# Masks of units 10 to 23 added by VectorE instead of TensorE

**Trace summary.** How to read it: one execution, slowest core, us unless ns; L and a number is a source line. 1 busy time by engine, 2 the same in 40 slices (tenths; PEclk the granted TensorE clock), 3 DMA queues, 4 the chain that set the end, 5 groups by cost and what they waited for, 6 DMA issues and landing times.

```text
span 525.7 us, 10133 instructions
## 1 busy us (share of the span) xinstructions
PE 507.4 (97%) x4279; PEld 460.0 (88%) x4281; DVE 271.1 (52%) x507; ACT 228.4 (43%) x401; POOL 97.6 (19%) x67
## 2 busy tenths in 40 slices
PE   7879899999999999999999999999999999999996
PEld 3668789889989989889999899898998989989995
DVE  5988368565755515576226726156261462806260
ACT  3788625567544745473016552314223036224221
POOL 1677813028200550304005000000000000000000
PEclk9999999999999999999999999999999999999999
DMA  8995334004400100202004000200002000020002
GB/s 271 323 272 146 117 123 143 1 19 150 134 2 1 46 24 1 80 2 81 1 1 153 24 1 0 81 2 0 1 1 99 2 2 0 1 82 0 1 8 93
DMA packets 14285, 32.73 MB, mean 62 GB/s; under 512 B 1696, under 2 KB 2080, under 8 KB 14240
## 3 DMA queue, kind: packets, MB, share of 16 engines
q1 hardware_dynamic: 13952, 31.79, 19.7%
q10 hardware_dynamic: 288, 0.30, 0.2%
HBM read 27.36 MB, written 4.72 MB: 61 GB/s over the span
## 4 chain that ended last, share of the span: by engine, by line
PE 89%; DVE 4%; DMA 2%; POOL 2%; ACT 1%; issue 1%; DVEq 0%
PE psum L916 27%; PE psum L918 26%; PE psum L917 26%; PE psum L908 2%; PE psum L895 2%; PE psum L882 2%; DMA vv<-v_dram 2%; PE psum L1002 2%; PE psum L946 1%; DVE probs L681 1%; DVE rowmax L677 1%; PE psum L875 1%; DMA near<-near_dram 1%; POOL z_lo L456 1%; POOL probs L445 1%
## 5 line engine op out<-in xcount | busy, mean ns | idle before, releaser
L916 PE MATMUL psum<-w_tok_hi,z_hi 128*128 128x288 f32 x288 | 87.3, 303 | 2.3 <-POOL z_lo L456 1.1
L917 PE MATMUL psum<-w_tok_lo,z_hi 128*128 128x288 f32 x288 | 84.8, 294 | 0.0
L918 PE MATMUL psum<-w_tok_hi,z_lo 128*128 128x288 f32 x288 | 84.8, 294 | 0.0
L916 PEld LDWEIGHTS psum<-w_tok_hi,z_hi 128*128 128x128 f32 x288 | 54.0, 188 | 3.9 <-issue 1.4
L917 PEld LDWEIGHTS psum<-w_tok_lo,z_hi 128*128 128x128 f32 x288 | 54.1, 188 | 0.0
L918 PEld LDWEIGHTS psum<-w_tok_hi,z_lo 128*128 128x128 f32 x288 | 54.0, 188 | 0.0
L456 POOL TENSOR_TENSOR z_lo<-trig,z_hi 128x1152 fp32r<-128x1152 f32 (+2 forms) x13 | 32.2, 2478 | 60.0 <-ACT z_hi L534 59.9
L743 DVE TENSOR_TENSOR xT<-psum,xT 128x288 f32<-128x288 f32 x32 | 14.5, 456 | 53.5 <-PE psum L918 53.5
L916 PE MATMUL psum<-u_hi,w_ch_hi 128*128 128x288 f32 x128 | 37.8, 295 | 1.2 <-DVE u_lo L754 1.2
L916 PE MATMUL psum<-w_sp_hi,vn_hi 128*128 128x288 f32 x128 | 38.5, 301 | 0.0
L917 PE MATMUL psum<-w_sp_lo,vn_hi 128*128 128x288 f32 x128 | 37.7, 295 | 0.0
(11 more groups left out here) (147 smaller groups left out, 1220.9 us busy)
## 6 DMA issues: line engine op xcount, KB each, us to landing
qk<-qk_dram SPq DMA_DIRECT2D x24, 416.0 KB, 4.8
vv<-v_dram SPq DMA_DIRECT2D x24, 288.0 KB, 4.3
stage<-w_dram SPq DMA_DIRECT2D x20, 256.0 KB, 3.0
out_dram<-result SPq DMA_DIRECT2D x16, 256.0 KB, 2.0
stage<-w_dram SPq DMA_DIRECT2D x14, 288.0 KB, 6.3
out_dram<-result SPq DMA_DIRECT2D x4, 128.0 KB, 2.3
bias<-w_dram SPq DMA_DIRECT2D x1, 288.0 KB, 2.7
near<-near_dram ACTq DMA_DIRECT2D x1, 224.0 KB, 4.1
```

Source lines behind the costliest of these rows:

```text
L916: nc.tensor.matmul(out, sh, mh, start=(first and i == 0), stop=False)
L917: nc.tensor.matmul(out, sh, ml, start=False, stop=False)
L918: last = nc.tensor.matmul(out, sl, mh, start=False, stop=(final and i == len(steps) - 1))
```

**Timings so far.**

- device time, median of three: 527.79 us (527.23 to 531.8)
- span of the profiled execution: 525.7 us, clock of TensorE 0.999
- TensorE busy: 507.4 us (97%)
- VectorE busy: 271.1 us (52%)
- ScalarE busy: 228.4 us (43%)
- GpSimd busy: 97.6 us (19%)
- mask products, all 24 units (96 instructions): 7.7 us busy
- chain that ended last: TensorE 89%, VectorE 4%

**Task.**

```python
scores = scale * np.matmul(q, k.transpose(0, 1, 3, 2))
pos = np.arange(S)
rel = pos[:, None] - pos[None, :]
mask_plain = (rel >= 0) & (rel < window)                                # window = 32
mask_dil = (rel >= 0) & (rel < window * dilation) & (rel % dilation == 0)   # dilation = 4
masks = np.stack([mask_plain if h < H // 2 else mask_dil for h in range(H)], axis=0)
scores = np.where(masks[None, :, :, :], scores, -1000000000.0)
scores = scores - np.max(scores, axis=-1, keepdims=True)
attn = np.exp(scores)
attn = attn / (np.sum(attn, axis=-1, keepdims=True) + 1e-09)
x = attn @ v                       # heads side by side: (B, S, 512)
...
theta = x @ w_theta                # z = x*cos(theta), x*sin(theta)
u = x + w_tok_r @ (x * cos) + w_tok_i @ (x * sin)
o = u + relu(u @ w_ch)
...                                # a second layer with w_in, w_spatial, w_out
```

**Patch.** From unit 10 on TensorE writes no mask; each score product starts its own sum. VectorE reads the scores out of PSUM, adds the bf16 mask and writes f32 to `probs` in SBUF. The maximum is taken from there and subtracted in place. The banks are free for the next unit after the addition. The new first operation also has the wait for the place in `probs` (`probs_turned`).

```diff
+        def hides(i):
+            first = MASK_AT[i % GB]
+            return near[:, P + first * TK:P + first * TK + SW] if first < NEAR else mask[:, (first - NEAR) * TK:(first - NEAR) * TK + SW]
...
                 dve.wait_ge(scored, i + 1)
+                if i >= EARLY:
+                    dve.wait_ge(probs_turned, i - RP + 1)
+                    nc.vector.tensor_tensor(probs[:, i % RP].rearrange("q (e t) k -> q e (t k)", e=2), psum[:, at:at + 2, 0:SW],
+                                            hides(i)[:, None, :].to_broadcast([P, 2, SW]), ALU.add).then_inc(masked_ready, 1)
+                    dve.wait_ge(masked_ready, i - EARLY + 1)
+                    scores = mine
                 nc.vector.tensor_reduce(highest, scores, AX.X, ALU.max).then_inc(max_ready, 1)
                 dve.wait_ge(max_ready, i + 1)
-                if i >= RP:
+                if RP <= i < EARLY:
                     dve.wait_ge(probs_turned, i - RP + 1)
-                nc.vector.tensor_tensor(probs[:, i % RP].rearrange("q (e t) k -> q e t k", e=2), scores,
-                                        highest[:, :, :, None].to_broadcast([P, 2, UT, TK]), ALU.subtract).then_inc(centered_ready, 1)
+                nc.vector.tensor_tensor(mine, scores, highest[:, :, :, None].to_broadcast([P, 2, UT, TK]),
+                                        ALU.subtract).then_inc(centered_ready, 1)
...
-                if before is not None:
+                if before is not None and before >= EARLY:
+                    pe.wait_ge(masked_ready, before - EARLY + 1)
+                elif before is not None:
                     pe.wait_ge(centered_ready, before + 1)
                 if i == EARLY:
                     pe.wait_ge(u_ready, FRONT)
-                for c in range(PAIRS):
-                    for e in range(2):
-                        half = slice(e * D, (e + 1) * D)
-                        nc.tensor.matmul(psum[c * TQ:(c + 1) * TQ, at + e, 0:SW], near[half, e * D:(e + 1) * D], hides[half],
-                                         start=True, stop=False)
+                if i < EARLY:
+                    for c in range(PAIRS):
+                        for e in range(2):
+                            half = slice(e * D, (e + 1) * D)
+                            nc.tensor.matmul(psum[c * TQ:(c + 1) * TQ, at + e, 0:SW], near[half, e * D:(e + 1) * D], hides(i)[half],
+                                             start=True, stop=False)
...
-                                                    start=False, stop=(t == UT - 1))
+                                                    start=(i >= EARLY), stop=(i >= EARLY or t == UT - 1))
```

More of the change, by code:

```diff
@@ L184, in build @@
         weight_ready = {name: sem("ready_w_" + name) for name in COLS if pieces[name]}
+        masked_ready = sem("masked_ready")
         scored, max_ready, centered_ready, exp_ready, sum_ready, den_ready, rden_ready, probs_ready, probs_turned, probsT_ready = (
@@ L347, in bank @@
             return psum[:, bank_of[key][0], :]
-        def rows(s):
-            return P if s < FULL else TAIL
+        def hides(i):
+            first = MASK_AT[i % GB]
+            return near[:, P + first * TK:P + first * TK + SW] if first < NEAR else mask[:, (first - NEAR) * TK:(first - NEAR) * TK + SW]
         def tokens(n):
@@ L675, in center @@
                 highest = rowmax[:, i % 2, :].rearrange("q (e t) -> q e t", e=2)
+                mine = probs[:, i % RP].rearrange("q (e t) k -> q e t k", e=2)
                 dve.wait_ge(scored, i + 1)
+                if i >= EARLY:
[4 more added lines that the diff above has]
+                    scores = mine
                 nc.vector.tensor_reduce(highest, scores, AX.X, ALU.max).then_inc(max_ready, 1)
                 dve.wait_ge(max_ready, i + 1)
-                if i >= RP:
+                if RP <= i < EARLY:
                     dve.wait_ge(probs_turned, i - RP + 1)
-                nc.vector.tensor_tensor(probs[:, i % RP].rearrange("q (e t) k -> q e t k", e=2), scores,
-                                        highest[:, :, :, None].to_broadcast([P, 2, UT, TK]), ALU.subtract).then_inc(centered_ready, 1)
+                nc.vector.tensor_tensor(mine, scores, highest[:, :, :, None].to_broadcast([P, 2, UT, TK]),
+                                        ALU.subtract).then_inc(centered_ready, 1)
             def sums(t):
@@ L862, in score @@
                 keys = qk[:, slot, QW:QW + KW].rearrange("p (c k) -> p c k", c=PAIRS)
-                first = MASK_AT[i % GB]
                 if i == UNITS:
@@ L870, in score @@
                     pe.wait_ge(u_ready, FRONT)
-                hides = near[:, P + first * TK:P + first * TK + SW] if first < NEAR else mask[:, (first - NEAR) * TK:(first - NEAR) * TK + SW]
-                for c in range(PAIRS):
-                    for e in range(2):
-                        half = slice(e * D, (e + 1) * D)
-                        nc.tensor.matmul(psum[c * TQ:(c + 1) * TQ, at + e, 0:SW], near[half, e * D:(e + 1) * D], hides[half],
-                                         start=True, stop=False)
+                if i < EARLY:
[4 more added lines that the diff above has]
+                                             start=True, stop=False)
                 pe.wait_ge(qk_in[slot], 16 * (i // SLOTS + 1))
```

**After the run.** About level: a run takes 0.35% more time than it did.

| | before | after |
|---|---|---|
| device time, median of 21 runs each | 527.6 us | 529.56 us |
| range | 526.81 to 531.8 | 528.81 to 533.54 |
| ratio after / before | | 1.0035, 95% interval 1.0023 to 1.0048 |
| span of the profiled execution | 525.7 us | 528.7 us |

The change made the kernel slower by 0.35%, 1.9 us. I had forecast 1.9 us the other way.

What follows compares the result with a forecast made beforehand. TensorE was taken to set the time. Gains of 3.5 us and 1.2 us, 4.7 us in all, less a new wait of 2.8 us gave -1.9 us: 525.9 us predicted, range 523.7 to 528.6.

Steps and rivals of the forecast that it cites:

- a new wait of TensorE at two places: After units 15 and 21, theta products wait for VectorE's longer path to xs_lo: about 1.4 us, twice, 2.8 us.
- units 10 to 23 each spend 0.25 us of that chain on the mask products, 14 × 0.25 = 3.5 us: TensorE's mask products in units 10 to 23: dropping them was to save 0.25 us a unit, 3.5 us.
- The five pairs: Units 12/13, 14/15, 16/17, 20/21, 22/23: second unit no longer waits for the first's subtraction; about 0.25 us each, 1.2 us.
- xs_lo begin 6.9 us after: After units 15 and 21: two additions stretch the first unit's start to xs_lo from 5.33 to 6.9 us.
- theta 7.8 us after: After units 15 and 21: theta starts no sooner than 7.8 us, first xs_lo taking 0.93 us; TensorE there after about 6.5.
- Mostly it has room: VectorE, one more pass per unit like the 757 ns subtraction: it mostly has room, except after units 15 and 21.
- The rival of the prediction: Additions cost twice the subtraction and VectorE's delay reaches turns of pairs without x behind them: about 530 us; no chance given.

**Why the prediction was wrong.**

The change made the kernel 1.9 us slower (ratio 1.0035, 1.0023 to 1.0048) where 1.9 us faster was forecast. The forecast was a gain of TensorE (3.5 us from the mask products and 1.2 us from five pairs of units, 4.7 us) less a new wait of TensorE at two places (2.8 us). The wait is there and has its size. The gain is not.

**The main cause of the slowdown.** After units 15 and 21 (a unit is one of 24 pieces of the attention) VectorE's work for two units stands between the scores and the first `xs_lo`, the low part of the attention's result, and the theta products of TensorE wait for that. Before, VectorE and TensorE were ready for theta at the same time (the first xs_lo ended at 143.73 us, theta began at 143.88, right behind the mixing products). With one more pass a unit VectorE came later than TensorE: TensorE waited 2.9 us for xs_lo in two places (1.5 us the longest), and 1.5 us were lost from the last unit to theta each time. Moving that xs work ahead of the last unit, with the change otherwise whole, brought the kernel from 1.0035 to 0.9958 of before (0.9936 to 0.9979), while the same move in the kernel before gave 0.9994 (0.9971 to 1.0017). That was foreseen.

**The step that failed: "units 10 to 23 each spend 0.25 us of that chain on the mask products, 14 × 0.25 = 3.5 us".** The chain put 0.25 us on the mask products, but the work around them overlaps with them. Without them the distance from one unit's turn (the transposition of its result) to the next fell from 6.00 to 5.91 us, 0.09 us; for 14 units that makes about 1.3 us, not 3.5. With the mask products merely left out, and nothing put in their place, the whole kernel gained 1.7 us (0.9967, 0.9947 to 0.9987), 0.8 us by the spans of runs at full clock and 1.1 us in the trace. The Trainium skill, "TensorE: Matmul & The Clock Gate", section "Back-to-back issue gap", gives N / 2.4 + 2.5 ns as the gap of an isolated product at full clock, and says that at large N this is more than a stream of products takes; for 288 columns that is an estimate of 0.12 us if the four on their quadrants run together. The trace lies near it, and not near the chain's 0.25: the score products began 0.15 us sooner.

**The five pairs, forecast at 0.25 us more each.** The forecast was that in five pairs of units without mixing products between them TensorE waits for the subtraction, and no longer would. Only in one pair (12 and 13) had it stood idle, for 0.9 us; in the other four it had work until then, and the mask products began 0.90 us after the turn before them where they began 0.75 us after it elsewhere, 0.15 us later. From one unit's scores to the next all five took 2.50 us before and 2.40 with the mask products left out. In the kernel after they took 1.84, 2.70, 2.29, 3.10 and 2.29 us. So the early release gave 0.56 us in the first pair and 0.11 us in the third and the fifth, 0.8 us of the 1.2 forecast, and in the other two the turn waited for GpSimd's division (0.34 and 0.73 us, idle time of TensorE), so that they grew longer. The release matters in another way too: with the new pass and the old release every pair took 3.2 us, and the kernel 1.0073 of before.

**The account.** From the lag of one trace behind the other, unit 10 to unit 23: gains of 0.72 us (10 to 15), 0.18 (theta to 16), 0.47 (16 to 20) and 0.36 (theta to 23), 1.7 us in all. Losses of 1.51 us (15 to theta), 0.61 (20 to 21) and 1.51 (21 to theta), 3.6 us in all. The sum is 1.9 us. The gain was overrated by 3.0 us (4.7 against 1.7), over 2 us of it in the mask products; the losses at the two theta stages, 3.0 us, are near the 2.8 that I took off, and the 0.6 us were not in the forecast.

**What was right by luck.** The forecast let xs_lo begin 6.9 us after the first of the two units' additions began, and it did (137.01 to 143.91). But it put theta 7.8 us after and TensorE's arrival at 6.5, and these were 8.65 (145.66) and about 7.15. The first xs_lo takes 1.61 us, not a third of 2.80: GpSimd's division is under way beside it, and the two behind it take 0.7 us each. TensorE came later since it had saved less and had waited 0.7 us before unit 21. The two errors cancelled in the difference. Beside the division the first xs_lo took 0.9 us longer in the kernel before too, where it was just in time; by this row some 0.9 of the 1.5 us of each wait hang on it, an estimate that no run tested.

**What was missed.** The new subtraction has both inputs in SBUF, and where GpSimd's z_lo (an operation of 2.66 us for the mixing) was under way it took 2.65 to 3.20 us in place of 0.76, four times. That delayed VectorE, GpSimd's division behind it, and TensorE 0.7 us before unit 21; it is 0.5 to 0.6 us of the loss. With GpSimd's z_lo cut to 8 columns the same subtractions took 758 ns, with the third pass added but PSUM still read they took 757 ns, and with the masked scores of four units left in PSUM 758 ns and the 0.6 us were gone. "Mostly it has room" was wrong as well for units 12 to 15 and 16 to 21: there the chain of waits runs on VectorE from the first unit's addition on.

**The rival of the prediction**, 530 us by additions at twice the cost and late turns, came close in time (529.56 us) and was half right in mechanism. The additions cost no more than the subtraction (743 ns against 757). Late turns were real, by way of GpSimd, of 0.3, 0.3 and 0.7 us, but the two that cost time (0.3 and 0.7) stood in pairs that do have the xs work behind them.

**What stays open.** Why TensorE's clock falls in some executions and not in others. Whether a GpSimd division kept out of the first xs_lo's time would shorten the wait for theta. And whether leaving the masked scores of four units in PSUM pays in device time once the xs work is early: the intervals (0.9962, 0.9940 to 0.9983, against 0.9960, 0.9940 to 0.9980) don't say.

**What to carry to other kernels.**

What an instruction holds of the chain of waits is not what its removal gives. Where successive products overlap, compare the distance between two landmarks with and without it, or leave the work out in one run to see what there is to win at most. When work moves to an engine with room on average, look for the stretches where that engine already finishes level with the critical one; here moving the stage that others wait for ahead of the work that nobody hurries for turned 1.0035 of the time before into 0.996. And when an operation's input moves from PSUM to SBUF, count its inputs in SBUF and look at what GpSimd does at that time.

**What the runs showed of the hardware.**

A VectorE operation with both inputs in SBUF was not done before a GpSimd operation in its time was; it ended 0.6 us after that one's end, all four times. The timeline of the kernel after (start us, us, engine, line, what) at unit 18:

```profile
126.66 0.75 DVE L686 TENSOR_REDUCE rowmax<-probs 128x6 f32<-128x576 f32 x1
126.82 2.66 POOL L458 TENSOR_TENSOR z_lo<-trig,z_hi 128x1152 fp32r<-128x1152 f32 x1
...
127.45 2.65 DVE L690 TENSOR_TENSOR probs<-probs,rowmax 128x576 f32<-128x576 f32 x1
```

GpSimd's z_lo ends at 129.48 and the subtraction at 130.10. The ten subtractions with both inputs in SBUF that kept their 0.76 us had no GpSimd operation in their time. The first xs_lo behind units 15 and 21, with both inputs in SBUF too, took 1.60 us beside GpSimd's division and ended 0.54 us behind it; those without it took 0.68 us, in both kernels. The maximum, with one input in SBUF, kept its 0.75 us though z_lo began in its time, and GpSimd's own operation kept its 2.66 us. The Trainium skill, "SBUF — State Buffer", section "Who interferes with whom", says that a `tensor_tensor` of VectorE with both inputs in SBUF contends with GpSimd's reads and that `tensor_reduce` on trn2 never does. By that rule, the trace agrees, in both halves.

Adding in place in PSUM cost VectorE about the same as adding into SBUF (740 to 767 ns an operation against 728 to 759).
